# Heads of 192 tokens: five matmuls of 384 columns in place of ten of 192

### What is the reference?

```python
scores = scale * np.matmul(q, k.transpose(0, 1, 3, 2)) + bias
attn = np.exp(scores - np.max(scores, axis=-1, keepdims=True))
attn = attn / (np.sum(attn, axis=-1, keepdims=True) + 1e-09)
x = np.matmul(attn, v)                       # the change acts on this product
# x as (2304, 512)
h = x @ moe_w_in                             # 512 -> 2048
x = (h - np.tanh(h)) @ moe_w_out             # 2048 -> 512
g, val = x @ moe2_w_gate, x @ moe2_w_val     # 512 -> 1536 each
out = (g * (1.0 / (1.0 + np.exp(-g))) * val) @ moe2_w_out
```

### What does the change do?

For heads of 192 tokens, probabilities and remainders, which lie behind one another in `wbuf`, are read as one moving operand of 2 x 192 columns, so each of the five chunks of v is loaded once and not twice. The product of the probabilities lands in columns 0 to 191 of the bank, that of the remainders in columns 192 to 383. ScalarE copies 384 columns of one half of the partitions to a new tile `x_parts`; VectorE adds the other half to it (384 columns, `v_x`), and then adds its two halves of 192 columns into `x_stage` (`v_sum`). What needs the finished `x_stage` of units 4 and 5 waits for `v_sum`; the bank counts as free at `v_x`. Heads of 384 tokens are unchanged.

```diff
@@ declarations
+        with ExitStack() as under:
+            under.enter_context(nc.sbuf_tensor("below_parts", [P, tail + S + 2 * FULL * TOK], F32))
+            x_parts = under.enter_context(nc.sbuf_tensor("x_parts", [P, TOK], F32))
...
+        v_sum = sem("v_sum")
...
+        def pt_both(hd):
+
+            both = wbuf[:, tail + S:tail + S + 2 * FULL * TOK].rearrange("p (a n) -> p a n", a=2)
+            return [both[:, :, c * width(hd):(c + 1) * width(hd)] for c in range(JC)]
+
+        def shorts(hd):
+            return hd.n - FIRST_OF[B]
@@ ScalarE, o_part
                 eng.wait_ge(e_o, hd.n + 1)
+                if not ended(hd):
+                    wait(eng, v_sum, shorts(hd))
+                    eng.activation(x_parts[rows, :], o_bank(moe)[other, 0:TOK], ACT.Copy).then_inc(a_o, 1)
+                    return
                 eng.activation(x_stage[rows, hd.h // 2, hd.col0:hd.col0 + width(hd)],
                                o_bank(moe)[other, 0:width(hd)], ACT.Copy).then_inc(a_o, 1)
@@ ScalarE, x_high
-                eng.wait_ge(v_x, FIRST_OF[u] + PER[u] * (H - 2))
+                if u < B:
+                    eng.wait_ge(v_x, FIRST_OF[u] + PER[u] * (H - 2))
+                else:
+                    eng.wait_ge(v_sum, FIRST_OF[u] - FIRST_OF[B] + PER[u] * (H - 2))
@@ VectorE, x_out
                 eng.wait_ge(a_o, hd.n + 1)
+                if not ended(hd):
+                    parts = x_parts[rows, :]
+                    eng.tensor_tensor(parts, o_bank(moe)[rows, 0:TOK], parts, ALU.add).then_inc(v_x, 1)
+                    eng.wait_ge(v_x, hd.n + 1)
+                    eng.tensor_tensor(x_stage[rows, hd.h // 2, hd.col0:hd.col0 + width(hd)], parts[:, 0:width(hd)],
+                                      parts[:, width(hd):TOK], ALU.add).then_inc(v_sum, 1)
+                    return
                 x = x_stage[rows, hd.h // 2, hd.col0:hd.col0 + width(hd)]
                 eng.tensor_tensor(x, o_bank(moe)[rows, 0:width(hd)], x, ALU.add).then_inc(v_x, 1)
@@ VectorE, x_high_last
-                eng.wait_ge(v_x, FIRST_OF[u + 1])
+                if u < B:
+                    eng.wait_ge(v_x, FIRST_OF[u + 1])
+                else:
+                    eng.wait_ge(v_sum, FIRST_OF[u + 1] - FIRST_OF[B])
@@ TensorE, output
-                for part in range(2):
-                    for c in range(chunks_of(hd)):
-                        mm = eng.matmul(bank, vv[:, c, :, :].rearrange("p a d -> p (a d)"), pt_of(hd, part)[:, c, :],
-                                        start=part == 0 and c == 0, stop=not ended(hd) and part == 1 and c == JC - 1)
                 if ended(hd):
+                    for part in range(2):
+                        for c in range(FULL):
+                            eng.matmul(bank, vv[:, c, :, :].rearrange("p a d -> p (a d)"), pt_of(hd, part)[:, c, :],
+                                       start=part == 0 and c == 0, stop=False)
                     mm = eng.matmul(bank, vv[:, FULL, :, :].rearrange("p a d -> p (a d)"), pt_end(hd),
                                     start=False, stop=True)
+                else:
+                    both = o_bank(moe)[:, 0:TOK].rearrange("p (a n) -> p a n", a=2)
+                    for c, pt in enumerate(pt_both(hd)):
+                        mm = eng.matmul(both, vv[:, c, :, :].rearrange("p a d -> p (a d)"), pt,
+                                        start=c == 0, stop=c == JC - 1)
                 mm.then_inc(e_o, 1)
```

### What did one profiled run look like?

One profiled execution on the slowest core, in us unless ns is written; L12 is line 12 of the kernel. 1 busy time (PEld: TensorE's weight loads), 2 busy tenths in 40 slices (PEclk: granted clock), 3 DMA queues, 4 the chain that ended last, 5 costly groups with the idle time before them and its releaser, 6 DMA issues.

```text
span 1170.0 us, 20481 instructions
## 1 busy us (share of the span) xinstructions
PE 1143.0 (98%) x7138; PEld 1044.9 (89%) x7138; DVE 769.2 (66%) x1644; ACT 593.0 (51%) x1210; POOL 609.4 (52%) x645
## 2 busy tenths in 40 slices
PE   7799999999999999999999999999999999999998
PEld 4466899999999999999899999899999999999997
DVE  8977888766665666666766624677787546665453
ACT  7987666665565555555655534533334212331212
POOL 1266777656566567777777726355652113221212
PEclk9999999999999999999999999999999999999999
DMA  7798765453444425544544343265547735364442
GB/s 220 221 275 252 213 194 162 115 147 106 122 134 122 118 81 158 138 138 138 155 135 136 97 171 131 75 255 209 196 175 248 255 141 188 128 216 161 181 144 100
DMA packets 83126, 191.53 MB, mean 164 GB/s; under 512 B 17872, under 2 KB 38352, under 8 KB 78416
## 3 DMA queue, kind: packets, MB, share of 16 engines
q1 hardware_dynamic: 83024, 190.23, 51.3%
HBM read 148.11 MB, written 42.07 MB: 163 GB/s over the span
## 4 chain that ended last, share of the span: by engine, by line
PE 62%; issue 23%; POOL 6%; DVE 5%; ACT 3%; DMA 1%; POOLq 0%; SPq 0%; DVEq 0%; ACTq 0%
PE ps_y L1756 16%; PE ps_h L1737 15%; PE ps_s L1651 6%; PE ps_pt L1708 6%; PE ps_pt L1670 5%; POOL fr L877 3%; PE ps_h L1879 2%; PE ps_pt L1879 2%; PE ps_y L1904 2%; PE ps_pt L1737 1%; DVE feat L1280 1%; PE ps_s L1904 1%; PE ps_y L1636 1%; PE ps_pt L1680 1%; DMA w_blocks<-w_chunks 1%
## 5 line engine op out<-in xcount | busy, mean ns | idle before, releaser
L1756 PE MATMUL ps_y<-fr,wbuf 128*128 128x384 f32 x1152 | 230.0, 337 | 0.0
L1737 PE MATMUL ps_h<-fr,wbuf 128*128 128x384 f32 x1056 | 206.6, 339 | 0.8 <-DVE g_b L1349 0.4
L1756 PEld LDWEIGHTS ps_y<-fr,wbuf 128*128 128x128 f32 x1152 | 198.2, 188 | 0.8 <-POOL fr L787 0.8
L949 ACT ACTIVATE prob<-prob,negmax 128x576 f32<-128x576 f32 (+1 forms) x160 | 124.0, 775 | 121.1 <-DVE negmax L1316 120.7
L1737 PEld LDWEIGHTS ps_h<-fr,wbuf 128*128 128x128 f32 x1056 | 181.6, 188 | 2.3 <-DVE g_b L1349 0.9
L782 POOL TENSOR_SCALAR prob<-prob,rowinv 128x576 f32<-128x576 f32 (+1 forms) x160 | 134.2, 840 | 85.5 <-DVE rowinv L1327 85.3
L877 POOL TENSOR_TENSOR fr<-tanh_b,fr 128x384 fp32r<-128x384 f32 x36 | 36.6, 1016 | 265.0 <-ACT fr L1188 265.0
L787 POOL TENSOR_TENSOR fr<-g_b,fr 128x384 fp32r<-128x384 f32 x96 | 101.2, 1054 | 123.6 <-ACT fr L980 123.6
L1879 PE MATMUL ps_h<-wbuf 128*128 128x384 f32 x756 | 152.6, 336 | 1.4 <-DVE sums L1556 1.4
L1879 PE MATMUL ps_pt<-wbuf 128*128 128x384 f32 x756 | 152.6, 336 | 0.8 <-DVE sums L1541 0.7
L1182 ACT ACTIVATE fr_plain<-sums 128x384 f32<-128x384 f32 x72 | 37.9, 526 | 221.3 <-DVE sums L1561 173.8
(11 more groups left out here) (162 smaller groups left out, 1897.6 us busy)
## 6 DMA issues: line engine op xcount, KB each, us to landing
wbuf<-w_scratch SPq DMA_DIRECT2D x24, 1792.0 KB, 7.3
w_scratch<-wbuf SPq DMA_DIRECT2D x12, 1792.0 KB, 6.6
biasb<-bias_scratch SPq DMA_DIRECT2D x64, 288.0 KB, 3.2
raw<-k_t SPq DMA_DIRECT2D x59, 288.0 KB, 3.0
biasb<-bias_scratch SPq DMA_DIRECT2D x64, 216.0 KB, 2.8
bias_scratch<-w_raw SPq DMA_DIRECT2D x72, 144.0 KB, 2.9
biasb<-bias_scratch SPq DMA_DIRECT2D x64, 144.0 KB, 3.1
w_raw<-w_chunks SPq DMA_DIRECT2D x16, 512.0 KB, 5.2
```

The costliest lines, as they stand in the source:

```text
L949: eng.activation(row, row, ACT.Exp, scale=-1.0, bias=negmax[0:hd.rows, col], accum_out=rowsum[0:hd.rows, col]).then_inc(a_exp, 1)
L1737: mm = eng.matmul(hidden_bank(u, c)[:, 0:TOK], w[:, cols], x[:, d, :], start=d == 0 and i == 0, stop=d == KC - 1 and i == 2)
L1756: mm = eng.matmul(ps_y[:, d, 0:TOK], w[:, cols], g[c % 2], start=c == 0 and i == 0, stop=c == C1 - 1 and i == 2)
```

### How fast was the old version?

| | before |
|---|---|
| time, median of three runs | 1172.06 us |
| time of the profiled execution | 1171.75 us |
| span of the profiled execution | 1170.0 us |
| TensorE matmuls, busy | 1143.0 us (98%) |
| TensorE weight loads, busy | 1044.9 us (89%) |
| VectorE, busy | 769.2 us (66%) |
| ScalarE, busy | 593.0 us (51%) |
| GpSimd, busy | 609.4 us (52%) |
| L1708, 192 columns, x320 | 43.5 us busy, mean 282 ns of one |
| L1708, 384 columns, x192 | 37.3 us busy, mean 335 ns of one |

### What did the forecast say?

The prediction took TensorE to bound the kernel here, but counted the chain from product to next transposes: 31 x 0.12 us plus 0.6 at two unit ends, about 4 us slower, so 1176 us, range 1171 to 1180.

### Faster or slower?

About level: a run takes 0.43% more time than it did.

The changed kernel takes 1176.79 us, the median of five runs (1175.96 to 1178.20), against 1171.41 us of the kernel before in the same comparison: a ratio of 1.0043 with a 95% interval of 1.0032 to 1.0054. It is slower by about 5.4 us. The span of the profiled execution went from 1170.0 to 1175.0 us at a granted clock of 1.00 in both.

What follows compares the result with a forecast made beforehand.

Steps and rivals of the forecast that it cites:

- TensorE time saved: Product matmuls of 192-token heads: five of 384 columns take 0.85 us, not 1.11; 0.26 us in each of 32 heads, some 8.
- The wait that ends last: Before the next transposes: their 0.17 us idle is already a wait for the sum, so the chain of 2.28 us counts.
- The terms: Chain from product to transposes: matmuls 0.19 us shorter, release perhaps 0.05 sooner, copy and first sum 0.36 longer; about 0.12 longer.
- The second sum: After the bank is free: falls into VectorE's idle time, except at two unit ends, perhaps 0.3 us each.
- TensorE bounds the kernel where the change acts: In the shown slot of a 192-token head, TensorE's weight loads follow one another almost without a gap.
- The rival: The 0.17 us is no wait, five matmuls release the copy 0.4 us sooner: up to 8 us saved; over 0.2% faster 0.09.

### Why was the prediction right?

The main cause of the measured 5.4 us (5.0 in the profiled spans): the next transposes write the PSUM bank out of which the product is copied and summed, so they wait for matmuls, copy and first sum. That chain grew from 2.29 to 2.41 us or a little more in each of 31 slots, 4.1 us together; most of the rest lies at two unit ends, where the next layer's input also waits for the second sum. The wide matmuls shorten the chain by 0.21 us; the copy (0.33 to 0.49 us) and the first sum (0.35 to 0.55) lengthen it by 0.36. With the wide matmuls alone (copy and sum left at 192 columns) the kernel took 1165.39 us, with the wide copy and sums alone (the ten narrow matmuls put back) 1182.45, with neither 1171.7 and with both 1176.79.

- *TensorE time saved.* The prediction put this at 0.26 us a head, some 8 us, and said that this saving would become idle time before the transposes. The product holds TensorE for 0.81 instead of 1.11 us, 0.30 less, and the idle time of the weight loads before the transposes in a slot rose from 0.17 to 0.55 us. TensorE's busy time fell by 4.6 us while the span rose by 5.0.
- *The wait that ends last.* The prediction took it that the 0.17 us before the transposes were already a wait for the sum. That held: they load 0.11 or 0.12 us after the sum's end in the kernel before, in the one after and in the two with half of the change each, and with each of them the slot is as much longer or shorter as this chain. And with one piece of the dense layer (three matmuls) put ahead of the transposes of the kernel before, its 0.17 us of idle time were gone: they were a wait.
- *The terms.* Forecast was a chain longer by 0.12 us (matmuls -0.19, release -0.05, copy and sum +0.36); measured were 2.29 to 2.41 in one slot, also 0.12, and 0.13 in the mean of all 31. From the product's first load to the copy's start it takes 1.23 us in place of 1.46, so the two terms forecast at -0.24 together came to -0.23. The durations at 384 columns came from heads of 384 tokens in the same kernel, and held to the hundredth (0.49 and 0.55).
- *The second sum.* Expected to fall into VectorE's idle time, save at the two unit ends, with 0.3 us each. In one slot it took 0.80 us, where the old sum of that width took 0.35, and still the stretch from the transposes to the next product stayed at 5.09 us. At the unit ends 0.45 us were added to one slot (8.10 to 8.55) and 0.52 to the way from the last product to the next layer (4.55 to 5.07). Some 0.13 us of each are the longer chain again, as copy and first sum lie on that way too, so the second sum is left with 0.3 to 0.4: about as forecast.
- *What was not right.* "TensorE bounds the kernel where the change acts" was wrong, though nothing in the sum hung on it. A slot is a closed loop of two chains: product to transposes, and transposes to product, the latter 5.09 us in the kernel before, in the one after and with either half of the change. TensorE's work only just fits beneath both, which is why its busy share doesn't tell: from 600 to 630 us of the kernel before the profile has TensorE's matmuls busy for 30.00 of 30.00 us. Yet with the wide matmuls alone, which hold TensorE for 0.30 us less, a slot fell by 0.21 us only, as much as the chain. With one dense piece (0.5 us) moved from the second stretch to the first, the wait before the transposes disappeared, a wait of 0.67 us before the product came in its place, and the kernel before got 12 us slower; the one after took 1178.26 us in place of 1176.79, no gain either. Both had been expected to gain from it.
- *The rival.* That five matmuls release the copy 0.4 us sooner and the kernel takes 1164 us: with the wide matmuls alone they release it 0.21 us sooner. A kernel of 1165.39 us came out only with copy and sum left at 192 columns, which leaves the remainders' half of the product out of the result.

The Trainium skill's page "PSUM — Partial Sum Buffer", section "PSUM bank collisions raise a hardware error", says that TensorE may not write a bank while ScalarE or VectorE read the same quarter of its partitions (32 of them), other columns included. No run here shows it; by that page, free columns of a bank in use would not have lifted the wait.

### What carries over to other kernels?

An engine that is 98% busy need not be the bound: look at what ends last before each group, and whether the work of a slot closes a loop of waits. When matmuls are merged, follow the result: what reads the wider result may stand on the same loop, and here it cost 0.36 us where the matmuls gave 0.21. Before work is moved to fill a wait, check what it was filling where it stood.

### What did the runs show of the hardware?

VectorE's sum of two halves of an SBUF tile, 64 x 192 each, took 0.35 us where GpSimd was idle:

```profile
677.60 0.35 DVE L1379 TENSOR_TENSOR xy_stage<-x_parts 64x192 f32<-64x192 f32 x1
```

It took 0.80 us, from 609.91 to 610.71, in a slot where a GpSimd instruction ran from 609.50 to 610.49 us. With one column in place of 192, in another kernel with GpSimd's instruction at the same times, it still took 0.55 us, and ended at 610.51 us: neither ended before GpSimd's instruction. The Trainium skill's page "SBUF — State Buffer", section "Who interferes with whom", says that a VectorE instruction with two SBUF inputs contends with a GpSimd instruction that reads SBUF, and that the SBUF ports which the two share are an exclusive lock; the trace agrees, with 0.55 us for a single column, which took 0.16 us at its shortest.

TensorE's matmuls of 192 columns followed each other at 0.11 us (ten in 1.11), those of 384 columns at 0.16 (five in 0.81), at a granted clock of 1.00: twice the columns for 1.5 times the time.
